# Reading the attention state for four heads at once, with the diagonal blocks picked by the stores

### Which function is being tuned?

```python
B, H, S, Ns, D = (8, 8, 512, 32, 64)
xread = softmax(scale * x @ state.T) @ state      # tokens read the state
a2 = softmax(scale * state @ x.T)                 # 32 x 512 for each head
sread = a2 @ x                                    # 32 x 64 for each head
attn_out = concatenate([xread, sread], axis=2)    # B, H, 512 + 32, 64
x = attn_out.transpose(0, 2, 1, 3).reshape(4608, 512)
x = moe(x)     # 8 experts, each token to the one of its largest logit
return mlp(x)  # 512 -> 2048 -> 512
```

### What was edited?

`read_state` takes all 128 columns of `a2T` for a group of four heads as weights, and the 256 columns of x of these heads as moving data: 8 products of 256 columns instead of 32 of 64 in a batch. The result has 128 partitions, in which the blocks of a head with its own x lie on the diagonal and the other blocks are not used. `srow` grows to 128 partitions, the copy takes all of `ps_sr`, and each of the two stores becomes four, one for each place of a head in its group, with pieces of 64 elements. The waits on the stores count four times as many.

```diff
-        srow = sb("srow", [NS, DM], c=ab)
+        srow = sb("srow", [P, DM], c=ab)
...
-                sp.dma_start(stail[at:at + NS, NS * (b - 1) // P, :], srow[:]).then_inc(tail_loaded, 16)
-                sp.dma_start(rows_x[XT * P + NS * (b - 1) + 1:XT * P + NS * b + 1, :], srow[:]).then_inc(sr_stored, 16)
+                read = [srow[h * NS:(h + 1) * NS, :].rearrange("p (g h d) -> p g h d", g=2, d=D)[:, :, h, :] for h in range(GH)]
+                for h in range(GH):
+                    sp.dma_start(stail[at:at + NS, NS * (b - 1) // P, :].rearrange("p (g h d) -> p g h d", g=2, d=D)[:, :, h, :],
+                                 read[h]).then_inc(tail_loaded, 16)
+                for h in range(GH):
+                    sp.dma_start(rows_x[XT * P + NS * (b - 1) + 1:XT * P + NS * b + 1, :]
+                                 .rearrange("p (g h d) -> p g h d", g=2, d=D)[:, :, h, :], read[h]).then_inc(sr_stored, 16)
...
-                dve.tensor_copy(srow[:], ps_sr[0:NS, :]).then_inc(sr_copied, 1)
+                dve.tensor_copy(srow[:], ps_sr[:]).then_inc(sr_copied, 1)
...
-                    for cc in range(SC):
-                        mm = pe.matmul(ps_sr[0:NS, h * D:(h + 1) * D],
-                                       a2T[:, h // GH, cc, (h % GH) * NS:(h % GH + 1) * NS],
-                                       xN[par][:, cc, h * D:(h + 1) * D], start=(cc == 0), stop=(cc == SC - 1))
-                    if h == H - 1:
+                    mm = pe.matmul(ps_sr[:, g * GH * D:(g + 1) * GH * D], a2T[:, g, cc, :],
+                                   xN[par][:, cc, g * GH * D:(g + 1) * GH * D], start=(cc == 0), stop=(cc == SC - 1))
+                    if part == 2 * SC - 1:
                         mm.then_inc(sr_ready, 1)
...
-                    for c, heads in enumerate(((2, 3), (4, 5), (6,), (7,))):
-                        read_state(b - 1, old_par, heads, early)
+                    for c, parts in enumerate(((2, 3), (4, 5), (6,), (7,))):
+                        read_state(b - 1, old_par, parts, early)
                         read_tokens(b - 1, old_par, c, early)
```

More of the change, by code:

```diff
@@ L844, in set_scatter @@
                 pool.wait_ge(scatter_set, s + 2)
-            pool.wait_ge(sr_stored, 16 * B)
+            pool.wait_ge(sr_stored, 16 * GH * B)
             for i in range(SC):
@@ L1025, in _ @@
                 x_squares(B - 1, c, False, junk_late)
-            act.wait_ge(tail_loaded, 16 * B)
+            act.wait_ge(tail_loaded, 16 * GH * B)
             for j in range(NT - XT):
@@ L1062, in _ @@
                 act.wait_ge(x_stored[i], 16 * B)
-            act.wait_ge(sr_stored, 16 * B)
+            act.wait_ge(sr_stored, 16 * GH * B)
             act.sem_inc(yrow_ready, 1)
@@ L1393, in copy_srow @@
                 if not early:
-                    dve.wait_ge(sr_stored, 16 * (b - 1))
-                    dve.wait_ge(tail_loaded, 16 * (b - 1))
-                dve.tensor_copy(srow[:], ps_sr[0:NS, :]).then_inc(sr_copied, 1)
+                    dve.wait_ge(sr_stored, 16 * GH * (b - 1))
+                    dve.wait_ge(tail_loaded, 16 * GH * (b - 1))
+                dve.tensor_copy(srow[:], ps_sr[:]).then_inc(sr_copied, 1)
             steps = [0]
@@ L1666, in _ @@
                 dve.wait_ge(x_stored[i], 16 * B)
-            dve.wait_ge(sr_stored, 16 * B)
+            dve.wait_ge(sr_stored, 16 * GH * B)
             def half_chunk(q, i, buf, half):
@@ L2097, in turn_probs, with read_state @@
                 mm.then_inc(tr_ready, 1)
-            def read_state(b, par, heads, early):
-                for h in heads:
-                    if h == 0:
+            def read_state(b, par, parts, early):
+                for part in parts:
+                    g, cc = part // SC, part % SC
+                    if part == 0:
                         pe.wait_ge(tr_copied, 4 * b + 2)
@@ L2179, in turn_tail @@
             def turn_tail(j):
-                pe.wait_ge(tail_loaded, 16 * (B - 1 + j))
+                pe.wait_ge(tail_loaded, 16 * GH * (B - 1 + j))
                 pe.wait_ge(s1_sub, B)
@@ L2199, in _ @@
             pe.wait_ge(reads_loaded[1], 32 * (B // 2))
-            read_state(B - 1, 1, range(H // 2), False)
+            read_state(B - 1, 1, range(SC), False)
             for k in range(2, 4):
                 turn_probs(B - 1, 1, k, False)
-            read_state(B - 1, 1, range(H // 2, H), False)
+            read_state(B - 1, 1, range(SC, 2 * SC), False)
             for t in range(FT):
```

### Where does the old version spend its time?

The page is one execution under the profiler, slowest core; times in us unless marked ns, Lnnn a source line. Parts: engine busy times, 40 slices in busy tenths (PEclk is TensorE's granted clock), DMA queues, the critical chain, the costliest instruction groups (busy, mean ns, idle before and its releaser), DMA issues.

```text
span 1338.3 us, 27053 instructions
## 1 busy us (share of the span) xinstructions
PE 1294.3 (97%) x9044; PEld 1183.8 (88%) x9045; DVE 896.0 (67%) x1369; ACT 685.7 (51%) x1230; POOL 410.9 (31%) x392
## 2 busy tenths in 40 slices
PE   8999899999969999999899999999989999999988
PEld 7888688888858888888899999999989999999988
DVE  7899842227464625346788888888987676776765
ACT  6887621114232323225477676776765444544553
POOL 3564121112222211212101111011116556555553
PEclk9999999999989999999899999999999999999999
DMA  8884471115577716252443444534676444444341
GB/s 284 279 290 154 159 262 44 39 44 192 184 248 270 238 43 228 74 172 65 131 143 118 148 127 125 150 113 145 210 234 193 145 126 134 131 136 139 117 94 33
DMA packets 154796, 206.11 MB, mean 154 GB/s; under 512 B 25984, under 2 KB 102784, under 8 KB 154240
## 3 DMA queue, kind: packets, MB, share of 16 engines
q1 hardware_dynamic: 147488, 185.00, 43.5%
q0 software_dynamic: 6112, 19.93, 4.4%
q10 hardware_dynamic: 1152, 0.66, 0.2%
HBM read 133.46 MB, written 71.57 MB: 153 GB/s over the span
## 4 chain that ended last, share of the span: by engine, by line
PE 61%; DVE 14%; issue 12%; POOL 4%; DMA 4%; ACT 3%; SPq 1%; DVEq 1%; ACTq 0%; POOLq 0%
PE ps_p L407 9%; PE ps_p L409 9%; PE ps_p L408 9%; PE ps_y L407 5%; PE ps_h L407 5%; PE ps_h L409 5%; PE ps_h L408 5%; PE ps_y L408 4%; PE ps_y L409 4%; DVE a_lo L1766 4%; POOL gs L875 3%; PE ps_hT L2219 2%; ACT a_hi L1160 2%; DVE a L1521 1%; PE ps_xT L2213 1%
## 5 line engine op out<-in xcount | busy, mean ns | idle before, releaser
L407 PE MATMUL ps_p<-w_hi,a_hi 128*128 128x256 f32 x952 | 268.6, 282 | 8.6 <-DVE a_lo L1766 6.4
L409 PE MATMUL ps_p<-w_hi,a_lo 128*128 128x256 f32 x952 | 267.8, 281 | 0.0
L407 PE MATMUL ps_p<-b_hi,w_hi 128*128 128x272 f32 x896 | 260.0, 290 | 7.7 <-DVE b_lo L1749 5.2
L408 PE MATMUL ps_p<-w_lo,a_hi 128*128 128x256 f32 x952 | 267.0, 280 | 0.0
L409 PE MATMUL ps_p<-b_hi,w_lo 128*128 128x272 f32 x896 | 260.0, 290 | 0.0
L408 PE MATMUL ps_p<-b_lo,w_hi 128*128 128x272 f32 x896 | 259.6, 290 | 0.0
L407 PEld LDWEIGHTS ps_p<-w_hi,a_hi 128*128 128x128 f32 x952 | 179.5, 189 | 11.0 <-DVE a_lo L1766 9.3
L408 PEld LDWEIGHTS ps_p<-w_lo,a_hi 128*128 128x128 f32 x952 | 179.8, 189 | 0.0
L409 PEld LDWEIGHTS ps_p<-w_hi,a_lo 128*128 128x128 f32 x952 | 179.8, 189 | 0.0
L407 PEld LDWEIGHTS ps_p<-b_hi,w_hi 128*128 128x128 f32 x896 | 170.4, 190 | 9.1 <-DVE b_lo L1749 5.9
L408 PEld LDWEIGHTS ps_p<-b_lo,w_hi 128*128 128x128 f32 x896 | 170.5, 190 | 0.0
(11 more groups left out here) (279 smaller groups left out, 2642.3 us busy)
## 6 DMA issues: line engine op xcount, KB each, us to landing
acts<-gb SPq DMA_DIRECT2D x128, 272.0 KB, 2.1
stage<-in_moe_w SPq DMA_DIRECT2D x32, 1024.0 KB, 5.4
gq<-acts SPq DMA_DIRECT2D x64, 512.0 KB, 4.8
xN_all<-in_xN SPq DMA_DIRECT2D x8, 1024.0 KB, 6.0
rows_x<-xrow SPq DMA_DIRECT2D x32, 256.0 KB, 2.8
out_rows<-orow SPq DMA_DIRECT2D x16, 512.0 KB, 5.7
yz<-rows_y SPq DMA_DIRECT2D x30, 256.0 KB
xs_all<-in_xT SPq DMA_DIRECT2D x7, 1024.0 KB, 6.7
```

The lines of the kernel that those rows point to most:

```text
L407: pe.matmul(out, s_hi, m_hi, start=start, stop=False, skip_group_check=resumed)
L408: pe.matmul(out, s_hi, m_lo, start=False, stop=False, skip_group_check=resumed)
L409: return pe.matmul(out, s_lo, m_hi, start=False, stop=stop, skip_group_check=resumed)
```

### How long did it take before?

| what | value |
|---|---|
| time, median of 3 runs | 1339.39 us (1339.25 to 1341.37) |
| the profiled execution's own time | 1340.09 us |
| its span in the trace | 1338.3 us |
| granted TensorE clock, mean | 0.992 |
| PE busy | 1294.3 us (97%) |
| DVE busy | 896.0 us (67%) |
| ACT busy | 685.7 us (51%) |
| POOL busy | 410.9 us (31%) |

### What was expected?

It took TensorE and VectorE as both nearly full in the attention turns, the chain mostly over VectorE. Small savings and the last store's cost summed to within half a microsecond of nothing: 1339.4 us, range 1336.8 to 1341.8.

### What happened to the run time?

Run time stayed within half a per cent, up by 0.44%.

The changed kernel takes 1345.15 us (median of 13 runs, 1340.50 to 1353.13), the kernel before 1340.31 us in the same comparison (13 runs, 1337.94 to 1342.70): a ratio of 1.0044, 95% interval 1.0031 to 1.0056. It is slower, by more than the range allowed, and it scatters over 12.6 us where the kernel before scatters over 4.8.

A forecast was written before the change was run, and what follows sets the result against it.

The forecast's parts named there:

- the size of TensorE's saving: State read in the attention turns: a quarter 0.94 us instead of 1.01, some 2 us in eight turns, about 0.3 on the chain.
- a little more may come back: Attention turns: beyond the roughly 0.3 us on the chain, a small unsized gain because tokens are read sooner.
- the chain ran over VectorE: Attention turns: the chain of waits runs mostly over VectorE and comes to TensorE for about 8 us.
- The added stores in the turns: SyncE's queue: six more issues a turn, about 0.6 us each, 3.6 us; a later batch's load moves back, counted as nothing.
- The slow way that the prediction named: 256-byte pieces crowd DMA engines and queue, each of eight turns loses 0.5 us, giving 1343.5 us; slower overall had chance 0.15.
- The last batch's store: End of attention: fourth store into the tail issued near 133.9 instead of 132.03, delaying the transposes, cost 0 to 0.9 us.
- The copy: VectorE's copy of the state rows: four times the partitions, as many elements in each, so its time stays.

### Why was the prediction wrong?

**The main cause.** The change took about 1.6 us of work a turn from TensorE, 1.3 of them in the state read itself, in a stage whose turn is set by VectorE, and that made the stage slower. TensorE's turn, from its first transpose to its last token product, went from 14.7 to 13.1 us, and a turn that nothing disturbed stayed at 15.0 us. The freed time became a wait of 1.9 us for VectorE's scaling of the probabilities, and after three of the five waits of over a microsecond at the start of a turn in the profiled execution the granted clock fell from 1.00 to 0.50, that is from 2.4 to 1.2 GHz. A product of 512 columns then took 0.43 instead of 0.23 us, and those turns took 16.5 to 18.7 us. Six turns lost 7.0 us together. That it is the missing work is shown by the kernel before with half of its state read left out, without any other change: its six turns took 97.5 us, those of the changed kernel 97.6, those of the kernel before 90.6, with the same waits and the same three falls of the clock in them. The times of all 13 runs fit: in nine of them the changed kernel's mean granted clock was 0.981 to 0.987, under the lowest of the kernel before (0.989), and these nine took 1343.9 to 1353.1 us; the other four took 1340.5 to 1344.4.

**A quicker TensorE also turned an order round, at no cost to the turns.** Tokens are read sooner, so ScalarE and then GpSimd begin sooner, and in two turns GpSimd's subtraction for the state now starts 0.47 us ahead of VectorE's for the weights instead of 0.55 us behind. VectorE's takes 3.4 us instead of 2.28 in all five profiled kernels with less TensorE work in the state read (3.40 or 3.41, also where products that nobody reads held the clock at 1.00), and 2.28 or 2.29 us in the three with the old amount. The Trainium skill, page "SBUF — State Buffer", section "SBUF: two separate sides", says that VectorE and GpSimd share a pair of ports as an exclusive lock, held for a whole instruction by the one that starts first; of VectorE's instructions it names, among others, those with two inputs in SBUF, as here, against a GpSimd one that reads SBUF. The trace agrees: GpSimd's takes 1.72 us when it is first and 2.91 when it is second, VectorE's 2.28 and 3.40. But a turn of the changed kernel with the long subtraction and granted clock 1.00 took 15.22 us from scaling to scaling, against 15.20 before, because a small later instruction of VectorE, which in both kernels ends together with another subtraction of GpSimd, took 1.51 us instead of 2.58. In the last batch a normalization was stretched in the same way, 2.22 instead of 1.22 us in the changed kernel; there the copy of the state rows came 0.3 us later than before, counted from the first product of state logits in the last turn.

**The step that failed: the size of TensorE's saving, and what it would do.** The prediction took a quarter of the state read down from 1.01 to 0.94 us and a turn from 4.0 to 3.8, by a product's rate of 0.24 us for 512 streamed columns. Measured from start to start, the first quarter went to 0.86 us, the next two to 0.68, and all the state read of a turn from 4.17 to 2.84 us. More important, it put the price of the freed time at nothing ("a little more may come back"), and none of its terms has a change of the clock. It saw that the chain ran over VectorE, so that TensorE's time was worth little, and did not ask what TensorE does with the time: it waits, and a wait has a price of its own here: 7.0 us in six turns of the profiled execution.

**The added stores in the turns: right.** Six more issues of 0.6 us each fitted into the queue. With the stores alone added to the kernel before, the six turns took 90.6 us as before. The slow way that the prediction named, crowded DMA engines and 0.5 us lost in each turn, did not happen; the time ended above the range for another reason.

**The last batch's store: right in the changed kernel, not in general.** The prediction gave the wait for the fourth store 0 to 0.9 us. In the changed kernel the transposes started 5.7 us after the copy instead of 4.8, so 0.9 us. With the stores alone they started 6.5 us after it, and that kernel was 3.1 us slower (1343.16 against 1340.08 us); in its profiled execution the store's wait made 1.7 of the 3.4 us that the end of the attention lost, a stretched normalization 0.7 and a fall of the clock 1.0. With the last batch stored as before, the cost was 2.0 us by the medians, with an interval that starts at none: there the last copy waited 1.67 us for the stores of the batch before. So the stores are a cause of their own at the end of the attention. In the changed kernel's profiled execution they account for 0.9 us.

**The copy: right.** 0.68 us for 128 partitions, 0.67 us for 32.

**What stays open.** How much of the 4.8 us of the median each part makes is not settled; the 7.0 us belong to one execution that was 6.2 us above the median. With products that nobody reads put into the wait, the granted clock stayed at 1.00 and the six turns lost 0.9 us instead of 7.0, but the time was 1344.73 us, no better than the changed kernel's median, though the mean granted clock of all its runs was back at 0.988 to 0.992. These products ran past VectorE's scaling and made two turns 0.6 us longer each, which is more than the 0.9 us; the end of the attention lost 1.3 us, 1.0 of them waiting for the last store. The rest of that median was not found. What the clock explains is seen best in the longest times: the changed kernel went up to 1353.13 us in 13 runs, with the wait filled none of six was above 1345.85 us.

### What carries over to other kernels?

Before work is taken from an engine that waits for another, ask what it will do with the time: TensorE idling one to two microseconds in every turn can lose half its clock, and the next products pay for it. Where one engine sets the turn, removing work from the others is no gain, and it moves the starts of everything behind them, so look for pairs that lie less than a microsecond apart and share something. Before a stretched instruction is called a loss, measure from one turn's mark to the next: here 1.1 us on the chain came back later in the same turn. A kernel whose best runs stay while its worst move off, as here from 1340.5 to 1353.1 us, points at the clock; compare the mean granted clock of every run with its time, since the profiled run may be either kind.

### What did the hardware show that was not expected?

- The fall of the clock is not the same at every wait. In the changed kernel's execution waits of 1.08, 1.86 and 1.94 us at the start of a turn were followed by it; waits of 1.97 and 1.88 us there, and of 1.21 and 1.08 us elsewhere, were not. The scatter of the times goes with it: 0.981 to 0.991 in the mean granted clock of the 13 runs, most of the long times at the low end.
- A product of 256 columns in fp32, two records, cost less between other products than its columns at the rate of a longer one would say: four records in 0.68 us, 0.17 us each, where the columns at 0.24 us for 512 give 0.24.
- Whether VectorE or GpSimd pays when they meet was decided by half a microsecond in the weight subtraction and by 0.04 us in the last batch of the kernel before, where the normalization started at 126.26 us and GpSimd's subtraction at 126.30. With the stores alone added GpSimd was 0.03 us ahead, and the normalization took 2.36 instead of 1.22 us.
